# Two-layer kernel after an attention: the first and last stretch of the layers with orders of their own, a second bank for the first input products

**Trace summary.** One profiled execution on the slowest core, in us unless ns is written; L12 is line 12 of the kernel. 1 busy time (PEld: TensorE's weight loads), 2 busy tenths in 40 slices (PEclk: granted clock), 3 DMA queues, 4 the chain that ended last, 5 costly groups with the idle time before them and its releaser, 6 DMA issues. The chain is left out here.

```text
span 1562.7 us, 28287 instructions
## 1 busy us (share of the span) xinstructions
PE 1509.7 (97%) x8269; PEld 1242.8 (80%) x8269; DVE 1432.4 (92%) x2257; ACT 1401.7 (90%) x2714; POOL 1237.9 (79%) x1352
## 2 busy tenths in 40 slices
PE   5999999979999999999999999999999999999986
PEld 5899999846788888888888888888888888888865
DVE  4788888727999999999999999999999999999997
ACT  1777777637999999999999999999999999999996
POOL 0444444405999999999999999999999999999998
PEclk9999999999999999999999999999999999999998
DMA  8110110000000000000000000000000000000000
GB/s 244 48 28 22 28 48 21 1 0 1 8 1 8 8 8 8 2 8 8 8 1 8 8 8 8 1 8 8 8 8 1 8 8 8 1 8 8 8 8 8
DMA packets 12330, 24.94 MB, mean 16 GB/s; under 512 B 1536, under 2 KB 1680, under 8 KB 11920
## 3 DMA queue, kind: packets, MB, share of 16 engines
q1 hardware_dynamic: 11424, 22.55, 4.8%
q10 hardware_dynamic: 752, 0.60, 0.1%
HBM read 16.85 MB, written 6.29 MB: 15 GB/s over the span
## 5 line engine op out<-in xcount | busy, mean ns | idle before, releaser
L270 POOL TENSOR_TENSOR cubic<-sq,lin_p 128x512 f32<-128x512 f32 x384 | 495.6, 1291 | 84.3 <-ACT sq L458 59.7
L261 POOL TENSOR_TENSOR rational<-newton,ratio 128x512 f32<-128x512 f32 x336 | 434.0, 1292 | 29.5 <-PE banks L1073 21.2
L1073 PEld LDWEIGHTS banks<-wout,rational 128*128 128x128 f32 x3072 | 399.8, 192 | 44.0 <-issue 11.0
L880 PE MATMUL banks<-x_hi,win_lo 128*128 128x512 f32 x768 | 387.1, 504 | 25.6 <-DVE ratio L747 13.5
L1073 PE MATMUL banks<-wout,rational 128*128 128x128 f32 x3072 | 402.7, 276 | 3.8 <-POOL rational L261 3.8
L882 PE MATMUL banks<-x_hi,win_hi 128*128 128x512 f32 x768 | 303.4, 395 | 0.0
L881 PE MATMUL banks<-x_lo,win_hi 128*128 128x512 f32 x768 | 302.9, 394 | 0.0
L476 ACT ACTIVATE lin_p<-banks,ab_raw 128x512 f32<-128x512 f32 x384 | 298.4, 777 | 1.0 <-PE banks L882 1.0
L730 DVE SCALAR_TENSOR_TENSOR banks<-sq,abs_b,banks 128x512 f32<-128x512 f32 x384 | 286.9, 747 | 2.9 <-ACT banks L468 2.5
L738 DVE SCALAR_TENSOR_TENSOR banks<-banks,ab_raw,cubic 128x512 f32<-128x512 f32 x384 | 288.3, 751 | 0.8 <-POOL cubic L270 0.8
L747 DVE SCALAR_TENSOR_TENSOR ratio<-banks,ab_raw,rcp 128x512 f32<-128x512 f32 x384 | 285.7, 744 | 1.8
(11 more groups left out here) (91 smaller groups left out, 2261.3 us busy)
## 6 DMA issues: line engine op xcount, KB each, us to landing
early<-in_kv_dram SPq DMA_DIRECT2D x24, 256.0 KB, 10.1
out_dram<-y_out SPq DMA_DIRECT2D x24, 256.0 KB, 2.0
neg_part<-in_q_dram SPq DMA_DIRECT2D x22, 256.0 KB, 2.7
early<-in_moe_w_in_dram SPq DMA_DIRECT2D x1, 1024.0 KB, 16.4
wout<-in_moe_w_in_dram SPq DMA_DIRECT2D x1, 1024.0 KB, 5.2
neg_part<-in_q_dram ACTq DMA_DIRECT2D x2, 256.0 KB, 9.3
early<-in_w_sr_dram ACTq DMA_DIRECT2D x1, 64.0 KB, 1.9
wout<-in_moe_w_out_dram SPq DMA_DIRECT2D x2, 0.5 KB, 12.6
```

What stands on the lines that cost most here:

```text
L261: nc.gpsimd.tensor_tensor(rational[:, m % 3, :], newton[:, m % 2, :], ratio[:, m % 2, :], ALU.mult).then_inc(s["rat_done"], 1)
L270: nc.gpsimd.tensor_tensor(cubic[:, m % 2, :], sq[:, m % 2, :], lin_p[:, m % 2, :], ALU.mult).then_inc(s["cubic_done"], 1)
L880: nc.tensor.matmul(dst, w[1], x[0], start=start, stop=False)
L1073: last = nc.tensor.matmul(banks[:, ACC2, t * P:(t + 1) * P], rational[:, m % 3, t * P:(t + 1) * P], wout2[:, c, :], start=(c == 0 and t == ...
```

**Timings so far.**

| stretch of the span, us | PE busy | DVE busy | ACT busy | POOL busy |
|---|---|---|---|---|
| whole span, 1562.7 | 97% | 92% | 90% | 79% |
| 340 to 350 (layer 1 of the first group alone) | 7.87 of 10 | 1.38 | 2.99 | 0.00 |
| 500 to 1450 (steady periods) | 950.00 of 950 | 945.95 | 945.33 | 885.38 |
| 1540 to 1550 (layer 2 of the last group alone) | 6.13 of 10 | 9.04 | 8.88 | 9.92 |

**Task.**

```python
attn_out = softmax(q @ k.T / sqrt(128)) @ k      # 12288 tokens x 128, k from 4x4-pooled kv
# layer 1 (2048 hidden)
h = x @ w_in
x = (maximum(h, 0) + alpha * minimum(h, 0)) @ w_out
# layer 2 (2048 hidden)
h = x @ w_in
P = a[0] + a[1] * h + a[2] * h * h + a[3] * h * h * h
Q = 1.0 + abs(b[0]) * abs(h) + abs(b[1]) * h * h
out = (P / (Q + 1e-06)) @ w_out
```

**Patch.** Four things. For the first group, the input products alternate between banks 0 and 1, so that `hidden1` of a block waits for the reading of the block two before it; from the second group on bank 0 is used as before. The first input product is put into the last attention step, and the splitting of the odd blocks of layer 1's output weights (`out1_hi`, `out1_lo`) into attention step 24. The lists of the first two periods and of everything from layer 1 of the last group on are written out, in orders of their own; the periods between keep their lists. In the last group, blocks 2, 6, 10, 14 and 15 are finished on VectorE, where blocks 4 and 12 were.

```diff
+LAST_DVE_FINAL = (2, 6, 10, 14, 15)
...
-        H1, ACC1, QV, H2, ACC2 = 0, 2, (3, 4), (5, 6, 1), 7
+        H1, ACC1, QV, H2, ACC2 = (0, 1), 2, (3, 4), (5, 6, 1), 7
...
-        BY_POOL_FINAL = tuple(c for c in range(BLOCKS) if c not in BY_DVE_FINAL)
+
+        def dve_finals(g):
+            return LAST_DVE_FINAL if g == GROUPS - 1 else BY_DVE_FINAL
+
+        def pool_finals(g):
+            return tuple(c for c in range(BLOCKS) if c not in dve_finals(g))
+
+        def finals_made(g, c, finals):
+            return g * len(finals(0)) + sum(b <= c for b in finals(g))
+
+        def kept(m):
+            return m % BLOCKS in dve_finals(m // BLOCKS)
+
+        def h1_bank(n):
+            return H1[n % 2 if n < BLOCKS else 0]
...
                     m = g * BLOCKS + c
-                    pool.wait_ge(s["newton_done"], made(g, c, BY_POOL_FINAL))
+                    pool.wait_ge(s["newton_done"], finals_made(g, c, pool_finals))
...
-            for p in range(GROUPS + 2):
+            cubic_term(0, 0)
+            cubic_term(0, 1)
+            correction(0, 0)
...
+            cubic_term(0, 15)
+            cubic_term(1, 0)
+            correction(0, 14)
+            for p in range(2, GROUPS):
...
                     nc.scalar.activation(pt_hi[:, c % 2, :], banks[:, P_T[c % 2], :], ACT.Copy).then_inc(s["pt_hi_done"], 1)
+
+            def out1_hi():
+
+                act.wait_ge(s["out1_scaled"], PIECES)
+                act.wait_ge(s["s_ready"], GROUPS * TILES)
+                nc.scalar.activation(wout1_hi[:], wout1_odd, ACT.Copy).then_inc(s["out1_hi_done"], 1)
...
+                if g == GROUPS:
+                    out1_hi()
...
                     weight_hi(raw_in[1], win2_hi, "in2", g - IN2_STEP)
-            act.wait_ge(s["out1_scaled"], PIECES)
-            act.wait_ge(s["s_ready"], GROUPS * TILES)
...
+                    part = neg_hi if c in SPLIT else neg_part
+                    nc.scalar.activation(part[:, c // 2 % 2, :], banks[:, h1_bank(n), :], ACT.Relu).then_inc(s["neg_done"], 1)

             def square(g, c):
...
-            for p in range(GROUPS + 3):
+            negative(0, 0)
+            negative(0, 1)
+            negative(0, 2)
...
+            negative(0, 13)
+            negative(0, 15)
+            negative(1, 0)
+            for p in range(2, GROUPS):
...
+
+            def out1_lo():
+
+                dve.wait_ge(s["out1_hi_done"], 1)
+                nc.vector.tensor_tensor(wout1_lo[:], wout1_odd, wout1_hi[:].bitcast(F32), ALU.subtract).then_inc(s["out1_lo_done"], 1)
...
+                if g == GROUPS:
+                    out1_lo()
...
                 if group(g):
-                    m, kept = g * BLOCKS + c, c in BY_DVE_FINAL
+                    m = g * BLOCKS + c
                     dve.wait_ge(s["rcp_done"], m + 1)
-                    if not kept:
-                        rational_ready(dve, m - 4 if (m - 2) % BLOCKS in BY_DVE_FINAL else m - 2)
-                    nc.vector.scalar_tensor_tensor(banks[:, QV[m % 2], :] if kept else newton[:, m % 2, :], banks[:, QV[m % 2], :],
+                    if not kept(m):
+                        rational_ready(dve, m - 4 if m >= 4 and kept(m - 2) else m - 2)
+                    nc.vector.scalar_tensor_tensor(banks[:, QV[m % 2], :] if kept(m) else newton[:, m % 2, :], banks[:, QV[m % 2], :],
...
-            for p in range(GROUPS + 3):
+            negative_lo(0, 1)
+            negative_lo(0, 3)
+            negative_lo(0, 5)
+            negative_lo(0, 7)
...
+            negative(0, 14)
+            negative_lo(0, 15)
+            hidden_lo(0)
+            negative_lo(1, 1)
+            denominator(0, 0)
+            denominator(0, 1)
...
+            quotient(0, 1)
+            denominator(0, 2)
+            for p in range(2, GROUPS):
...
+            quotient(GROUPS - 1, 6)
+            final(GROUPS - 1, 6)
+            check_product(GROUPS - 1, 7)
+            polynomial(GROUPS - 1, 7)
+            denominator(GROUPS - 1, 8)
+            quotient(GROUPS - 1, 7)
...
+            check_product(GROUPS - 1, 12)
+            quotient(GROUPS - 1, 12)
+            polynomial(GROUPS - 1, 13)
+            check_product(GROUPS - 1, 13)
+            denominator(GROUPS - 1, 14)
+            polynomial(GROUPS - 1, 14)
+            denominator(GROUPS - 1, 15)
+            quotient(GROUPS - 1, 13)
+            quotient(GROUPS - 1, 14)
+            check_product(GROUPS - 1, 14)
+            polynomial(GROUPS - 1, 15)
+            final(GROUPS - 1, 14)
+            check_product(GROUPS - 1, 15)
+            quotient(GROUPS - 1, 15)
+            final(GROUPS - 1, 15)
+            place_output(GROUPS - 1)


...
+            def hidden(dst, hi, lo, c, g):
+                w = (hi[:, c * P:(c + 1) * P], lo[:, c * P:(c + 1) * P])
+                cols = slice(g * GROUP, (g + 1) * GROUP)
+                return split_product(banks[:, dst, :], w, (x_hi[:, cols], x_lo[:, cols]), True, True)
+
+            def hidden1(g, c):
+                if group(g):
+                    if c == 0:
+                        pe.wait_ge(s["x_done"], g + 1)
+                    if g == 0 and c == 0:
+                        pe.wait_ge(s["in1_lo_done"], PIECES)
+                    n = g * BLOCKS + c
+                    if n >= 2:
+                        negative_ready(pe, n - 2 if n < BLOCKS else n - 1)
+                    hidden(h1_bank(n), win1_hi, win1_lo, c, g).then_inc(s["h1_ready"], 1)
...
                 transposed(g - 2, 5)
+                if g == STEPS - 1:
+                    hidden1(0, 0)
...
+                    if g == 0 and c == 0:
+                        pe.wait_ge(s["out1_scaled"], PIECES)
+                    if g == 0 and c == SPLIT[0]:
+                        pe.wait_ge(s["out1_lo_done"], 1)
...
-            for p in range(GROUPS + 3):
+            hidden1(0, 1)
+            linear(0)
+            hidden1(0, 2)
+            out1(0, 0)
+            hidden1(0, 3)
+            hidden1(0, 4)
+            out1(0, 1)
+            out1(0, 2)
+            hidden1(0, 5)
+            hidden1(0, 6)
...
+            out1(0, 12)
+            hidden1(0, 14)
+            hidden1(0, 15)
+            out1(0, 13)
+            out1(0, 14)
+            hidden1(1, 0)
+            out1(0, 15)
+            for p in range(2, GROUPS):
...
+            out2(GROUPS - 2, 11)
+            hidden2(GROUPS - 1, 0)
+            hidden2(GROUPS - 1, 1)
+            out2(GROUPS - 2, 12)
+            hidden2(GROUPS - 1, 2)
+            hidden2(GROUPS - 1, 3)
+            out2(GROUPS - 2, 13)
...
```

More of the change, by code:

```diff
@@ L271, in cubic_term @@
                                             ALU.mult).then_inc(s["cubic_done"], 1)
-            for p in range(GROUPS + 2):
+            cubic_term(0, 0)
+            cubic_term(0, 1)
+            correction(0, 0)
+            cubic_term(0, 2)
+            correction(0, 1)
+            final(0, 0)
+            final(0, 1)
+            cubic_term(0, 3)
+            cubic_term(0, 4)
+            correction(0, 2)
+            correction(0, 3)
+            final(0, 2)
+            cubic_term(0, 5)
+            final(0, 3)
+            cubic_term(0, 6)
+            correction(0, 5)
+            cubic_term(0, 7)
+            final(0, 5)
+            correction(0, 6)
+            cubic_term(0, 8)
+            final(0, 6)
+            correction(0, 7)
+            cubic_term(0, 9)
+            final(0, 7)
+            correction(0, 8)
+            cubic_term(0, 10)
+            correction(0, 9)
+            final(0, 8)
+            final(0, 9)
+            cubic_term(0, 11)
+            correction(0, 10)
+            cubic_term(0, 12)
+            final(0, 10)
+            cubic_term(0, 13)
+            correction(0, 11)
+            final(0, 11)
+            cubic_term(0, 14)
+            correction(0, 13)
+            final(0, 13)
+            cubic_term(0, 15)
+            cubic_term(1, 0)
+            correction(0, 14)
+            for p in range(2, GROUPS):
                 final(p - 2, 14)
@@ L317, in _ @@
                 cubic_term(p, 0)
+            final(GROUPS - 2, 14)
+            correction(GROUPS - 2, 15)
+            cubic_term(GROUPS - 1, 1)
+            final(GROUPS - 2, 15)
+            cubic_term(GROUPS - 1, 2)
+            correction(GROUPS - 1, 0)
+            final(GROUPS - 1, 0)
+            correction(GROUPS - 1, 1)
+            cubic_term(GROUPS - 1, 3)
+            final(GROUPS - 1, 1)
+            cubic_term(GROUPS - 1, 4)
+            correction(GROUPS - 1, 3)
+            cubic_term(GROUPS - 1, 5)
+            final(GROUPS - 1, 3)
+            correction(GROUPS - 1, 4)
+            final(GROUPS - 1, 4)
+            cubic_term(GROUPS - 1, 6)
+            correction(GROUPS - 1, 5)
+            final(GROUPS - 1, 5)
+            cubic_term(GROUPS - 1, 7)
+            cubic_term(GROUPS - 1, 8)
+            correction(GROUPS - 1, 7)
+            cubic_term(GROUPS - 1, 9)
+            final(GROUPS - 1, 7)
+            correction(GROUPS - 1, 8)
```

(413 more changed lines are left out.)

68 lines of the change are left out of this document (44 added, 24 removed).

**Forecast.** Layer 1 of the first group was taken as bound by a one-bank serial chain, with two banks by TensorE's work. About 12 us won there plus 1 us at the end: 1563.15 - 13 = 1550 us, range 1545.5 to 1555.

**Outcome.** The kernel now needs 0.86% less time.

The changed kernel takes 1548.36 us (median of six runs, 1547.80 to 1550.74) against 1562.93 us before: 14.57 us less, a ratio of 0.9914 with an interval of 0.9904 to 0.9924. The profiled execution took 1547.80 us with a span of 1546.0 us.

A forecast was written before the change was run, and what follows sets the result against it.

The forecast's parts named there:

- One bank was a serial chain: Layer 1 of the first group: one bank makes 4.02 us per block pair; with two, TensorE's own work becomes the limit.
- The removed wait: Start of layer 1: the earlier split removes TensorE's 3.09 us of waiting for the split of the output weights.
- The mis-sized term: Layer 1 alone with two banks: products 27 us at most, about 28.5 us with stalls and copy; about 12 us less.
- The steady periods: The 22 or so periods between both ends keep their lists; what is won ahead should arrive at the end whole.
- The end: Last group's tail: the last product on VectorE can follow the last quotient at once; 1 us won.
- The strongest way to the other side: Saturated last periods lose more than the start wins, TensorE's start staying gated: about 1567 us; chance of slower 0.02.

The follow-up runs named there:

- run 13: No run number: 13 counts passes in the latter run, the changed kernel with early weight split and early first product undone; 1555.11 us.

**Why the prediction was right, and where its sum was off.**

**The main cause.** The kernel is 14.6 us faster because layer 1 of the first group, which runs alone before the two layers overlap, takes 24.8 us and not 39.7. Undoing only the second bank for the input products brought 10.9 us of that stage back (1560.95 us in all), undoing only the early weight split and the early first product 6.2 us (1555.11 us in all). The two overlap by about 2 us, since the whole start makes 14.9. Why is not shown; a TensorE that waits for its bank anyway may lose less by a low clock. Both prices hold with the new order of instructions for the first two periods: no run had two banks with the old order, so what the order alone is worth stays open. The kernel with the new start and the old end took 1551.69 us, the one with the old start and the new end showed no difference (ratio 1.0002, 0.9993 to 1.0010).

**One bank was a serial chain.** This step held. The forecast took VectorE's 3.33 us of idle before each remainder pass as a sign that input product, positive part, remainder and next input product follow one another, and expected TensorE's own work to be the limit with two banks. With two banks no wait of TensorE is listed between 319.5 and 346.3 us, and a pair of blocks takes 2.95 us where it took 4.02; with only the second bank left out TensorE waited 8.7 us in all for a bank. The Trainium skill, page "PSUM — Partial Sum Buffer", section "Summary: rules for kernel authors", advises that matmuls target a different bank than the one being read. In this case's traces the program's own waits keep the two apart: with one bank TensorE waited up to 1.41 us for VectorE in front of an input product, and with two it did not.

**The removed wait.** The forecast took 3.1 us off for TensorE's wait for the weight split; they were there and went. It did not name a second cost that came with them: after the idle time TensorE's granted clock was 0.50 (1.2 GHz) from 326 to 331 us before the change, and in the run with the split and the first product put back it was so again from 328 to 333 us. The sum is not off by this, as the 37.3 us that it started from were measured with the low clock in them. Passes started every 0.43 us at that level and every 0.23 at 1.00 (2.4 GHz). In the latter run 13 passes at 0.20 us more each make an estimated 2.6 us. The Trainium skill, page "TensorE: Matmul & The Clock Gate", section "Wait — 56ns, not 53.3ns?", gives 426.7 ns from start to start at the low level and 215.7 ns at the high one for 512 columns; these traces agree for the low level. At the high one they show about 0.23 us with the split operands, and that figure is the one used here.

**The mis-sized term.** The forecast's sum for the start was 12 us, and 14.9 were measured. It gave 28.5 us to layer 1 with two banks; from TensorE's second input product (319.89 us) to the hand-over (345.56) it took 25.7. It priced a three-pass product at 0.81 us, from an instance whose first pass takes 0.34 us to the next start. No wait is listed before that instance, but passes right behind a listed wait have the same 0.34, as at 335.35 us before the change. In an uninterrupted row the product takes 0.69 us. That is 24 x 0.12 = 2.9 us over. One more three-pass product (0.8 us by the forecast's price) had gone into the attention stage without adding to it, and stalls and copy took about 0.7 us more than the 1.5 that the forecast gave them. The row was real but came from the one-bank state that the change removes.

**The steady periods.** The forecast had what is won ahead of them arrive whole at the end. It did: from the first group's hand-over to layer 2 to the last group's `linear` product it is 1094.3 us before and 1094.0 after, and between 1093.7 and 1094.5 in every run made.

**The end.** This step failed. One microsecond was forecast as won here, and the traces don't show it; the interval of the run with the new end alone (0.9993 to 1.0010) would still allow it. The last stage took 105.7 and 106.5 us in two traces with the old end, and 106.4, 107.6, 106.5 and 106.5 in four with the new one. The tail behind the last quotient did shrink, as forecast, from 7.75 to 6.1 us, 0.9 of it because the last eight output products ran at full clock (1.16 us, against 2.08 at half). The way from the last `x_lo` to the last quotient grew in exchange, from 51.1 to 53.6 us. Over these six traces the tail was 7.75 and 7.3 us with the old end and 6.1 to 6.7 with the new, and the way to the last quotient 51.1 and 52.4 us with the old and 53.0 to 54.2 with the new. The windows of the latter stretch, before and after:

```profile
1503.89:1554.95 51.06, 34.17 (x192) 28.03 (x192) 48.62 (x75) 45.96 (x85) 49.30 (x48) 0.93 0.02 6
```

```profile
1486.30:1539.90 53.60, 39.57 (x200) 33.55 (x199) 49.68 (x77) 46.37 (x86) 46.69 (x44) 0.81 0.02 6
```

In the order of TensorE, weight loads, VectorE, ScalarE and GpSimd: GpSimd has 2.6 us less to do, VectorE 1.1 us more, and VectorE stands idle for 3.9 us instead of 2.4. The longest waits of TensorE in both kernels are for a quotient, before it may write the next input product into that bank. The waits before, from 1503.9 us, and after, from 1486.3 us (us in total, times, longest):

```profile
PE banks L880 <- DVE ratio L747: 13.5, 12, 2.2
PE banks L1073 <- POOL rational L261: 3.8, 3, 2.0
```

```profile
PE banks L1345 <- DVE ratio L1054: 12.6, 8, 1.9
PE banks L1544 <- POOL rational L276: 1.4, 2, 1.2
```

With less work on GpSimd the second wait is shorter and the first nearly as it was. GpSimd was 97% busy there before, but most of TensorE's waiting was for VectorE's quotient. That this loop through the input product's banks is the limit is argued from the waits and not shown; a version with one more bank for it was not tried. With old lists and only block 15's product moved to VectorE the last stage took 104.9 us, in one trace. With the new lists on the other three engines, but the products left where they had been and GpSimd's old list, it took 113.8 us. So the new lists did not do without the moved products and GpSimd's new list, and the whole of them is no better than the old end. The granted clock is lower in the changed end (0.81 against 0.93 in the windows above); how much of the longer stretch it makes stays open.

**The strongest way to the other side** was that the last periods would lose more than the start wins. They did not: the last stage took 106.1 us on average in the two traces with the old end and 106.8 in the four with the new one, and the two farthest apart differ by 1.9 us.

**What to carry to other kernels.**

A stage in which no engine is full may be a chain: look for the buffer that makes the next step wait for the last reading of the one before, and count its engine times from instances that did not wait. Here the gain of such a stage reached the end whole, as the saturated periods behind it kept their length. A stage table over marker instructions showed that better than two medians did. Moving work off a nearly full engine won nothing here, where most of the waiting was in another loop.

**What the runs showed of the hardware that was not expected.**

A single idle time of 3.05 us ahead of the layers cost about 1.9 times its length, by the estimate of 2.6 us for the slower passes behind it: TensorE came back at 0.50 of its clock and stayed there from 328 to about 334 us, although it was at work for 4.78 of the 5 us from 328 to 333. In the stage with one bank but without that idle time it waited again and again, 1.5 us at the longest, and the granted clock stayed at 1.00 throughout.
